# Attention scores of two token tiles in one row of products

**Trace summary.** How to read it: one execution, slowest core, us unless ns; L and a number is a source line. 1 busy time by engine, 2 the same in 40 slices (tenths; PEclk the granted TensorE clock), 3 DMA queues, 4 the chain that set the end, 5 groups by cost and what they waited for, 6 DMA issues and landing times.

```text
span 981.5 us, 14719 instructions
## 1 busy us (share of the span) xinstructions
PE 974.5 (99%) x5665; PEld 868.2 (88%) x5665; DVE 429.1 (44%) x1220; ACT 305.6 (31%) x724; POOL 76.0 (8%) x102
## 2 busy tenths in 40 slices
PE   9999999999999999999999999999999999999998
PEld 6777899999999999999998999899999999999997
DVE  5888752222224333455728727636223522221221
ACT  6888641221223322122324422223112311111111
POOL 0011000000000000303304204212000000000000
PEclk9999999999999999999999999999999999999999
DMA  9960032202305511421606704422234412211200
GB/s 259 284 169 12 3 107 81 80 2 81 124 1 193 184 51 47 145 94 52 232 5 218 249 1 136 151 67 101 80 140 155 135 33 97 97 40 57 97 33 32
DMA packets 67223, 101.15 MB, mean 103 GB/s; under 512 B 27186, under 2 KB 34834, under 8 KB 67155
## 3 DMA queue, kind: packets, MB, share of 16 engines
q1 hardware_dynamic: 63666, 90.46, 28.8%
q0 software_dynamic: 3200, 9.45, 3.3%
q10 hardware_dynamic: 288, 0.31, 0.1%
HBM read 67.17 MB, written 33.03 MB: 102 GB/s over the span
## 4 chain that ended last, share of the span: by engine, by line
PE 95%; DVE 2%; DMA 1%; issue 1%; POOL 0%; ACT 0%; POOLq 0%; DVEq 0%; ACTq 0%
PE pair_bank L1206 13%; PE pair_bank L1208 13%; PE bank L1230 13%; PE bank L1229 13%; PE pair_bank L1207 13%; PE bank L1228 13%; PE bank L1101 3%; PE pair_bank L1079 3%; PE bank L1089 2%; PE bank L1278 2%; PE bank L1127 1%; PE bank L1111 1%; PE bank L1296 1%; PE bank L1243 1%; PE bank L1148 1%
## 5 line engine op out<-in xcount | busy, mean ns | idle before, releaser
L832 DVE SCALAR_TENSOR_TENSOR hl<-pair_bank,hh 128x384 fp32r<-128x384 f32 x192 | 106.8, 556 | 474.7 <-ACT hh L576 474.6
L576 ACT ACTIVATE hh<-pair_bank 128x384 fp32r<-128x384 f32 x192 | 94.3, 491 | 568.7 <-PE pair_bank L1208 568.7
L1206 PE MATMUL pair_bank<-uh,w1h 128*128 128x384 f32 x768 | 260.8, 340 | 0.1
L1208 PE MATMUL pair_bank<-uh,w1l 128*128 128x384 f32 x768 | 259.0, 337 | 0.0
L1207 PE MATMUL pair_bank<-ul,w1h 128*128 128x384 f32 x768 | 258.0, 336 | 0.0
L1228 PE MATMUL bank<-w2h,hh 128*128 128x512 f32 x576 | 227.3, 395 | 0.4 <-DVE hl L832 0.4
L1230 PE MATMUL bank<-w2h,hl 128*128 128x512 f32 x576 | 227.6, 395 | 0.0
L1229 PE MATMUL bank<-w2l,hh 128*128 128x512 f32 x576 | 226.8, 394 | 0.0
L1206 PEld LDWEIGHTS pair_bank<-uh,w1h 128*128 128x128 f32 x768 | 144.4, 188 | 8.5 <-issue 0.8
L1207 PEld LDWEIGHTS pair_bank<-ul,w1h 128*128 128x128 f32 x768 | 144.3, 188 | 6.9
L1208 PEld LDWEIGHTS pair_bank<-uh,w1l 128*128 128x128 f32 x768 | 144.1, 188 | 0.0
(11 more groups left out here) (112 smaller groups left out, 783.1 us busy)
## 6 DMA issues: line engine op xcount, KB each, us to landing
wraw<-w SPq DMA_DIRECT2D x64, 256.0 KB, 3.4
half<-res SPq DMA_DIRECT2D x36, 256.0 KB, 2.2
res<-half SPq DMA_DIRECT2D x12, 768.0 KB, 5.6
u_in<-un_t SPq DMA_DIRECT2D x12, 768.0 KB, 4.8
u_t<-acts SPq DMA_DIRECT2D x4, 1152.0 KB, 5.0
u_in<-u_t SPq DMA_DIRECT2D x6, 768.0 KB, 5.4
mixed<-res SPq DMA_DIRECT2D x18, 256.0 KB, 2.1
x<-mixed POOLq DMA_DIRECT2D x24, 192.0 KB, 5.5
```

The source lines that it names most:

```text
L576: nc.scalar.activation(hh[:, s % 2, :], hid_bank[s % 2][:, 0:GT], ACT.Relu).then_inc(s_hh, 1)
L832: nc.vector.scalar_tensor_tensor(hl[:, s % 2, :], hid_bank[s % 2][:, 0:GT], 0.0, hh[:, s % 2, :].bitcast(f32), ALU.max, ALU.subtract).then ...
L1206: mm(dst, w1h[:, f, c, :], uh[i][:, c, :], start=(c == 0), stop=False)
L1208: ins = mm(dst, w1l[:, f, c, :], uh[i][:, c, :], start=False, stop=(c == CT - 1))
```

**Starting point.**

- time, median of 3 runs: 983.51 us (983.48 to 983.63)
- the profiled execution's own time: 983.26 us
- its span in the profile: 981.5 us
- TensorE matmuls busy: 974.5 us (99%)
- TensorE weight loads busy: 868.2 us (88%)
- VectorE busy: 429.1 us (44%)
- ScalarE busy: 305.6 us (31%)
- score products (line 1079), start of the first and of the last: 6.2 us, 107.8 us
- stretch 81 to 108 us: matmuls, weight loads, VectorE, ScalarE busy: 26.84, 21.58, 22.89, 22.92 of 27 us
- granted TensorE clock: 1.00

**Task.**

```python
# q, k, v: (batch 4, heads 8, seq 576, head_dim 64), float32
scores = scale * np.matmul(q, k.transpose(0, 1, 3, 2))
rel = pos[:, None] - pos[None, :]
mask_local = (rel >= 0) & (rel < 32)                       # heads 0 to 3
mask_strided = (rel >= 0) & (pos[None, :] % 32 == pos[:, None] % 32)   # heads 4 to 7
scores = np.where(masks, scores, -1e9)
attn = np.exp(scores - np.max(scores, axis=-1, keepdims=True))
attn = attn / (np.sum(attn, axis=-1, keepdims=True) + 1e-09)
x = np.matmul(attn, v)
# then x -> moe(x) -> moe2(x): products with (512 x 2048) and (2048 x 512) weights
```

**Modification.** TensorE makes the scores of tiles g and g+1 one after the other when g is even, and none when g is odd. The even tile's scores lie in columns 0 to 255 of the two banks, the odd tile's in columns 256 to 511. Only the even tile waits, until all tiles before it are masked. VectorE masks an even tile once the scores of both tiles are done, and reads the odd tile from the other half.

```diff
 def mask_scores(n, b):                       # VectorE
-    dve.wait_ge(s_scores, g + 1)
+    dve.wait_ge(s_scores, g + 2 - g % 2)
...
-        c = k * (i % 2)
+        c = 2 * P * (g % 2) + k * (i % 2)

 def scores(n, b):                            # TensorE
-    dst = pair_bank
-    if g:
+    dst, half = pair_bank, 2 * P * (g % 2)
+    if g and g % 2 == 0:
         pe.wait_ge(s_masked, g)
...
-            ins = mm(dst[0:r, a, k * slot:k * slot + k], q_sb[h][b % 2][rows, slot, q0:q0 + r],
+            ins = mm(dst[0:r, a, half + k * slot:half + k * slot + k], q_sb[h][b % 2][rows, slot, q0:q0 + r],
                      k_sb[h][b % 2][rows, slot, k0:k0 + k], start=True, stop=True)

 def pe_step(n, b, cur, prev):
-    if cur:
+    g = NQ * b + n
+    if cur and g % 2 == 0:
         scores(n, b)
+        scores((g + 1) % NQ, (g + 1) // NQ)
```

**Estimate beforehand.** The prediction took TensorE to bound attention, where alone the change acts: 983.5 us, less 3.1 saved on score rows, plus 2.2 of new stalls, gives 982.6 us, range 979.8 to 986.5.

**After the run.** New time over old: 1.0020, so close to no change.

| | before | after |
|---|---|---|
| time, median of 20 runs each | 983.50 us (982.53 to 984.57) | 985.61 us (984.32 to 986.27) |
| ratio to before | | 1.0020, 95% interval 1.0013 to 1.0027 |
| the profiled execution's own time | 983.26 us | 985.85 us |
| its span | 981.5 us | 984.1 us |
| start of the first feed-forward product | 111.8 us | 114.6 us |

The change costs 2.1 us. The forecast was 982.6 us with 0.23 for slower by over 0.2%; the time lies inside the range that was given, but on its other side of the time before.

What follows compares the result with a forecast made beforehand.

Steps and rivals of the forecast that it cites:

- The bound of the stage: Attention stage: TensorE bounds it, at 4.7 us a pair before; TensorE itself wants about 4.6 us for a pair after.
- the ring: Attention: score rows, even masking, row sums, normalisation, odd masking; next pair may start at 4.1 to 4.5 us, handovers near 4.6.
- the slack of the ring before: Attention: the ring had 0.7 us of slack in every tile before, and next to none in a pair after.
- light steps to make good for heavy ones: Attention: with next to no slack in a pair, light steps can no longer all make good for heavy ones; no separate size.
- The saving of 0.14 us a pair: TensorE's score rows: two back to back lose the loader's 0.14 us once, not twice; 22 pairs save 3.1 us.
- the new stalls: Attention: stalls added by the tighter ring, 0.1 us a pair, 2.2 us in all.
- its slower side: Later batches: ring sets the pace, with VectorE's additions and mix copies; pairs lose 0.3 us against 0.14 gained, about 987 us.

**Why the change made the kernel slower, and the prediction did not see it.**

**The main cause.** Making the scores of two tiles in one row takes the score row out of the odd step, and that row was what covered the normalisation. There is one bank for the product of probabilities and values, so the product of the odd step has to wait until VectorE has normalised the tile before. In a light pair of the first batch TensorE then stands idle for 0.48 us, where the change gains 0.18 us, and the pair takes 4.25 us instead of 3.88. A second bank for that product removed the wait and took the changed kernel from 985.61 to 982.35 us. The kernel before gained less from the same bank (983.2 to 981.9 us), and between the two kernels that have it the pairing costs 0.5 us in place of 2.1: about 1.6 of the 2.1 us are the single bank's. Lengthening that one wait by masking the odd tile ahead of the normalisation gave 1001.94 us, with the wait at 1.02 us in the same pair, and a fall of the granted clock on top.

**The bound of the stage: right as a mean, wrong where it mattered.** The prediction said that TensorE wants about 4.6 us for a pair, and set the ring of 4.1 to 4.6 us against that. 4.6 is the mean over the stage, 4.7 us, less the saving. The light pairs of the first batch took 3.8 to 3.9 us (tiles 2 to 7), so by its own figure a ring of 4.1 us was already the longer one there: with a second bank, where the single bank no longer adds to it, the pair of tiles 6 and 7 took 4.06 us. It also put the slack of the ring before at 0.7 us in every tile, which is that of a heavier tile: in the light tile 6 the masking ended at 19.10 and the next score row began at 19.36 us, 0.26 us later. The prediction expected light steps to make good for heavy ones; in fact the light steps lose twice as much a tile as the others (1.24 us in 12 tiles against 1.40 us in 30). With pairs in the first 12 tiles alone the kernel took 984.18 us, 1.0 us over the time before. The Trainium skill, "Perfetto Trace Analysis", Optimization Strategy, says that a kernel may have several regimes, with another most-contended engine in each, and that the gaps are to be looked for within the timestamps of one. Here TensorE stays the most contended, but looking within one regime pays all the same: a light pair took 3.88 us, the mean pair 4.7 us.

**The saving of 0.14 us a pair: there in the rows, but not in the time.** The prediction said that the loader loses 0.14 us after each score row, and that two rows back to back lose it once. Two rows hold the loader up for 1.08 us against twice 0.63: 0.18 us less. It was not kept at the end: with a second bank and the odd tile masked first the paired kernel took 981.77 us, against 981.87 us for the unpaired one with that bank. What TensorE finished sooner it met other waits with: where all tiles are paired, a product of the mix waited 2.3 us for VectorE's additions, against 0.5 us in the unpaired ones.

**The ring: the wrong link, and so the wrong size.** The prediction closed the ring through the next pair's wait until both tiles are masked, and put the new stalls at 0.1 us a pair, 2.2 us in all. That wait exists, and grew from 1.0 to 2.5 us. The link that was missed is the product's wait for the normalisation (`pe.wait_ge(s_xn, g)`), which comes first in a light pair: the even step's product ends at 20.24, the normalisation at 21.10, the odd step's product starts at 21.25 and the next pair at 22.21 us, when the odd tile has been masked since 21.93. Neither masking has a part in that path. Masking the odd tile ahead of the other work shortens the prediction's ring; with the single bank it made the kernel 16 us slower, with two banks it left 981.77 us against 982.35. The prediction gave the product's wait for its bank no term at all. The term of the stalls is the one that failed: with 3.1 us saved, if the saving is taken as forecast, and 2.1 us lost in the end, they come to an estimate of 5.2 us, 0.24 us a pair, in place of 2.2 us.

**Why the rows did not warn.** The wait for the bank hardly showed before (0.4 us under its own name, on the matmuls), because the loader's idle time of 2.0 us before the product stood under "issue". With the second bank the kernel before had none of either and was 1.3 us faster. The Trainium skill, "Perfetto Trace Analysis", Optimization Strategy, says that the same gap repeated on the engine that should be saturated can mean that there is not enough room in SBUF or PSUM for the next tile; the trace agrees, since the gap of 0.48 us was gone with one more bank of PSUM.

**The other half of the banks costs nothing.** With the odd tiles' scores there, but each row in its own step, the kernel took 983.63 us against 983.18 us, within the noise. The even tile's masking waits for the second row because both rows lie in the same banks. The Trainium skill, "PSUM — Partial Sum Buffer", PSUM bank collisions raise a hardware error, asks for waits by bank and quadrant and not by address; no run here shows a collision.

**What stays open.** The 0.5 us that the pairing costs with two banks is hardly told from zero by the times; the two traces have 1.0 us. By them, the pairing costs 0.84 us behind the first batch with two banks and 1.40 with one, so more than half of the later loss is not the bank. There the ring through the maskings does work, made longer by VectorE's additions and copies for the mix, as the prediction had it on its slower side: from tile 38 to tile 40 the paired kernel takes 4.91 us with one bank and 4.90 with two, against 4.47 before, and in both the loader waits for the masking of tile 39 ahead of the next pair, for 0.67 and 0.77 us. How what is left divides between the maskings and the mix product's wait for VectorE was not measured apart.

**What to carry to other kernels.**

Before work is moved out of a step of a software pipeline, list every wait of the products that stay behind, and ask what the moved work was covering; in each step the single buffers are the ones to look at. Compare a new ring with the shortest step that the trace has, not with the mean over the stage. Time under "issue" just ahead of an instruction with a semaphore wait may be that wait.

**What the runs showed of the hardware.**

The kernel that left TensorE idle the most lost more than the idle time. With the odd tile masked first and one bank, the matmuls were busy for 12.05 of 15 us from 75 to 90 us, for all 5 us from 90 to 95, and for 4.10 of 5 from 95 to 100. The clock fell at about 100.1 us, inside a gap of 0.94 us (99.65 to 100.59) in which a product waited for the normalisation. Then it stood at 0.51 and 0.50, the lower level of 1.2 GHz, up to about 115 us. The pair of tiles 36 and 37, which ran into it, took 9.4 us from its score rows to the next, against 5.1 us in the changed kernel, where the clock stayed at 1.00. The changed kernel itself, with 25.6 of 27 us busy from 81 to 108 us, saw nothing of the kind.
